# Transposing a chunk's attention output one iteration later in a fused linear-attention and feed-forward kernel

### What does this kernel compute?

```python
def _attn_ref(q, k, v, alpha):            # q, k, v, alpha: (4, 8, 768, 48), float32
    for t in range(S):
        state = alpha[:, :, t, :, None] * state + np.einsum('bhd,bhe->bhde', k[:, :, t], v[:, :, t])
        y[:, :, t] = np.einsum('bhd,bhde->bhe', q[:, :, t], state)
    return y

def _moe_ref(x, w_in, w_out):             # (384 -> 2048 -> 384)
    h = x @ w_in
    sp = np.where(h > 20.0, h, np.log1p(np.exp(np.minimum(h, 20.0))))
    return (h * np.tanh(sp)) @ w_out

def _moe2_ref(x, w_in, w_out):            # (384 -> 2048 -> 384)
    h = np.maximum(x @ w_in, 0.0)
    return h * h @ w_out

x = attn_out.transpose(0, 2, 1, 3).reshape(B * S, H * D)
return _moe2_ref(_moe_ref(x))
```

### What does the change do?

Two stages of a chunk go one iteration later: PE's transposes of y from step 4 to step 5 (still at the end of the iteration), and the copies into x_hi on ACT and x_lo on DVE from step 5 to step 6 (still at the start of the iteration). The work, the instructions, the buffers and the semaphores stay as they are, and so do chunks 0 to 3, which are done before the loop.

```diff
@@ tensor, main loop @@
                 if (s := chunk_at(it, 2)) is not None:
                     att_scores(s)
-                if (s := chunk_at(it, 4)) is not None:
+                if (s := chunk_at(it, 5)) is not None:
                     att_transpose_y(s)
@@ scalar, main loop @@
                 if m == LAG and n > 0:
                     read_acc(n - 1)
-                if (s := chunk_at(it, 5)) is not None:
+                if (s := chunk_at(it, 6)) is not None:
                     att_x(s)
```

### Where does the old version spend its time?

The page is one execution under the profiler, slowest core; times in us unless marked ns, Lnnn a source line. Parts: engine busy times, 40 slices in busy tenths (PEclk is TensorE's granted clock), DMA queues, the critical chain, the costliest instruction groups (busy, mean ns, idle before and its releaser), DMA issues.

```text
span 974.3 us, 13181 instructions
## 1 busy us (share of the span) xinstructions
PE 942.4 (97%) x4772; PEld 784.6 (81%) x4772; DVE 647.9 (66%) x1118; ACT 444.6 (46%) x797; POOL 196.5 (20%) x169
## 2 busy tenths in 40 slices
PE   7889989999999999999999899999999999999998
PEld 7777778888888888888887677888888888888886
DVE  8879998888888888878868995534334333343332
ACT  2345556565655666566566553232232232322322
POOL 2434332222222222222234463300000000000000
PEclk9689999999999999999999999999999999999999
DMA  7523111111211131123003123010010010000000
GB/s 259 176 76 106 41 41 52 63 41 42 73 47 45 41 105 42 41 73 106 1 1 130 33 65 98 1 55 11 1 66 0 1 65 1 32 2 0 33 1 33
DMA packets 24193, 51.18 MB, mean 53 GB/s; under 512 B 2112, under 2 KB 9280, under 8 KB 24128
## 3 DMA queue, kind: packets, MB, share of 16 engines
q1 hardware_dynamic: 24128, 50.34, 15.5%
HBM read 40.89 MB, written 9.44 MB: 52 GB/s over the span
## 4 chain that ended last, share of the span: by engine, by line
PE 79%; DVE 12%; issue 4%; ACT 4%; DVEq 0%; POOL 0%; ACTq 0%; POOLq 0%
PE acc_ps L311 34%; PE up_ps L294 12%; PE up_ps L296 11%; PE up_ps L295 11%; PE bank_a L270 3%; PE bank_a L248 2%; DVE g L524 2%; DVE wout_hi L553 2%; ACT g_hi L387 1%; DVE e L511 1%; PE bank_b L276 1%; DVE win_hi L553 1%; PE bank_a L262 1%; DVE kk L447 1%; DVE qq L463 1%
## 5 line engine op out<-in xcount | busy, mean ns | idle before, releaser
L532 DVE TENSOR_TENSOR g_lo<-g,g_hi 128x512 fp32r<-128x512 f32 x192 | 132.3, 689 | 236.8 <-ACT g_hi L387 236.5
L369 ACT ACTIVATE h<-up_ps 128x512 f32<-128x512 f32 x192 | 114.6, 597 | 363.6 <-PE up_ps L296 363.5
L311 PE MATMUL acc_ps<-g_hi,wout_hi 128*128 128x512 f32 x576 | 227.8, 395 | 7.7 <-ACT res L397 4.2
L294 PE MATMUL up_ps<-x_hi,win_hi 128*128 128x512 f32 x576 | 230.5, 400 | 1.2 <-DVE x_lo L505 1.2
L296 PE MATMUL up_ps<-x_hi,win_lo 128*128 128x512 f32 x576 | 226.5, 393 | 0.0
L295 PE MATMUL up_ps<-x_lo,win_hi 128*128 128x512 f32 x576 | 226.2, 393 | 0.0
L311 PE MATMUL acc_ps<-g_hi,wout_lo 128*128 128x512 f32 x576 | 224.5, 390 | 0.0
L311 PE MATMUL acc_ps<-g_lo,wout_hi 128*128 128x512 f32 x576 | 224.3, 389 | 0.0
L618 POOL TENSOR_TENSOR e<-e,r 128x512 f32<-128x512 f32 x96 | 123.7, 1289 | 357.9 <-ACT r L382 357.9
L311 PEld LDWEIGHTS acc_ps<-g_hi,wout_hi 128*128 128x128 f32 x576 | 108.1, 188 | 35.5 <-DVE g_lo L532 7.2
L296 PEld LDWEIGHTS up_ps<-x_hi,win_lo 128*128 128x128 f32 x576 | 109.3, 190 | 23.7
(11 more groups left out here) (78 smaller groups left out, 862.9 us busy)
## 6 DMA issues: line engine op xcount, KB each, us to landing
att_in<-alpha SPq DMA_DIRECT2D x24, 256.0 KB, 2.9
att_in<-k SPq DMA_DIRECT2D x24, 256.0 KB, 3.6
att_in<-q SPq DMA_DIRECT2D x24, 256.0 KB, 4.3
stage<-w_in SPq DMA_DIRECT2D x8, 768.0 KB, 6.6
stage<-w_out SPq DMA_DIRECT2D x8, 768.0 KB, 4.7
att_in<-v SPq DMA_DIRECT2D x24, 192.0 KB, 2.4
mid_dram<-res SPq DMA_DIRECT2D x6, 768.0 KB, 5.5
att_in<-mid_dram SPq DMA_DIRECT2D x6, 768.0 KB, 5.6
```

What stands on the lines that cost most here:

```text
L294: pe.matmul(bank, win_hi[:, c, w], x_hi[:, n % 2, c, :], start=(c == 0), stop=False)
L311: last = pe.matmul(acc_ps[c][:, :], a, b, start=(m == 0 and i == 0), stop=(m == MT - 1 and i == 2))
L369: act.activation(h[:, it % HSLOT, :], up_ps[it % 2][:, :], func).then_inc(h_ready, 1)
L532: dve.tensor_tensor(g_lo[:, it % GSLOT, :], g[:, it % 2, :], g_hi[:, it % GSLOT, :].bitcast(F32), ALU.subtract).then_inc(glo_ready, 1)
```

### How long did it take before?

| what | value |
| --- | --- |
| time, median of 3 runs | 980.33 us (974.11 to 981.46) |
| profiled execution, its own time | 976.03 us |
| its span in the trace | 974.3 us |
| mean granted TensorE clock | 0.981 of full speed |
| PE busy | 942.4 us (97% of the span), 4772 instructions |
| DVE busy | 647.9 us (66%), 1118 instructions |
| ACT busy | 444.6 us (46%), 797 instructions |
| POOL busy | 196.5 us (20%), 169 instructions |

### Faster or slower?

The kernel now needs 0.96% more time.

The changed kernel takes 987.52 us (median of 4 runs, 986.68 to 987.76) against 978.16 us of the kernel before (median of 4 runs, 974.11 to 981.46): a ratio of 1.0096, 95% interval 1.0067 to 1.0125, so slower by 9.4 us. The profiled execution took 986.68 us, with a span of 984.9 us and a mean granted clock of 0.974.

What follows compares the result with a forecast made beforehand. PE was taken to bound the kernel, busy 83.47 of 84 us in the fourth tile. Boundaries 7.4 us, first tile about -3 and +2 to 4: some 6 us, from 980.3 to 986 us, 8 times in 10 between 979 and 992.

Steps and rivals of the forecast that it cites:

- The size of a boundary wait: At each of the last four tile boundaries PE idles about 1.85 us for x_lo; the four cost 7.4 us.
- Its cause: At the fifth tile's end ACT finishes its last operation at 496.87 us, then x_hi takes 0.49 us and x_lo 0.56 us.
- The first tile: Four waits for y, 10.0 us: 2 to 4 us gained, at most 5; the boundary after it may cost 2 to 4.
- The reading that DVE is the limit: In the first tile's stretch DVE is busy 80.99 of 86 us, so at most 5 us can come back.
- What the forecast denied: Later tiles show no such wait for y; nothing gives the loss back later, since PE has no other wait to shorten.
- The addition: Whole kernel: 7.4 us, plus about -3 and +2 to 4 for the first tile, taken as some 6 us.
- The strongest way to the other side: First tile gains its full 5 us, DVE and ACT catch up, boundary stalls only 1 us each: about 979 us.

### Why was the prediction right, and by which terms?

The main cause of the measured loss (987.52 against 978.16 us, 9.4 us) is the wait at the tile boundaries: the last chunk of a tile is now transposed and copied right where the next tile needs it. Moved alone, those five of the twenty chunks made the kernel slower by 7.2 us (986.31 against 979.1 us); with the fifteen others moved and those five left, it was 2.9 us faster (976.2 us; ratio 0.9978, interval up to 1.0002). Some 2 us of the 9.4 us are not the change's at all, but an uneven start.

- The size of a boundary wait. The forecast was that PE would stand 1.85 us at each of the last four boundaries, until ACT had ended its iteration and made x_hi (0.49 us) and DVE x_lo (0.56 us). The profile after shows waits of 1.5 us, but the four tiles that end in these boundaries were longer by 1.78 to 1.84 us with the last chunk late, whether the other chunks were late too or not. The term was right, and the two numbers agree: the wait in the list begins at the modelled end of the last transpose, 504.84 us, while PE could have issued the next matmul 0.24 us after the start of the transposes, at 504.59 us; it issued it at 506.37 us, 1.78 us later.
- Its cause. The sum put the wait down to ACT, busy with its last gate operation when PE is done. In the profile after ACT does start x_hi right behind it. With the transposes left in place and only the copies later the wait was 1.9 us, so the place of the copies alone makes it; with the copies left in place and only the transposes later 1.2 us remained, the bare chain of transposes and two copies. So ACT's order adds only 0.3 us to a chain that costs 1.2 us by itself. Both halves of the change reach the boundary, and undoing one does not help.
- The first tile. The forecast was a gain of about 3 us from the four waits for y (10.0 us), bounded by a DVE that is busy for 94% of that stretch, and a boundary of 2 to 4 us that takes it back. In one set of profiles the fifteen other chunks (three of them with their stages in this tile) gained 1.2 to 1.5 us, about half of the forecast, and the last one lost 2.3 to 2.6 us, within it: 1.1 us net. A second pair of profiles, with three more warm-up matmuls in both kernels, has 3.8 us net there, so the net loss of this tile is known only as 1 to 4 us. The reading that DVE is the limit was right, and the waits show it: 10.0 us for y before, and 1.1 us for y plus 9.1 us for x_lo after, 10.2 us. A wait on an engine that sets the pace moved to another place, it did not go.
- What was not in the forecast, inside the first tile: it is not DVE's own work alone that makes it late. With DVE's 16 weight copies given to ACT the first boundary wait fell from 6.1 to 4.7 us, with POOL's weight subtractions all but left out it fell to 2.1 us, with both to the 1.5 us of the other boundaries.
- What the forecast denied, outside it: it said that PE has no other wait to shorten, so that nothing comes back later. But the later place of the other chunks gains 0.3 to 0.6 us in each of tiles 2 to 4, 1.5 us in all. PE's waits for the copies of the accumulators from 170 to 500 us are 2.0 us before and 2.4 us with only the last chunks late, and 0.5 us both in the kernel after and with only the fifteen others late. The sizes fit; that the two are the same was not tested apart.
- The addition. 7.4 us for four boundaries, 3 us less and 2 to 4 us more make 6.4 to 8.4 us, and not the "some 6 us" that the forecast took, 986 us. Added up as written it would have said 987 to 989 us.
- What was missing in the sum: the start. The profile after begins its loop 3.8 us later than the profile before, with the same instructions up to there, because the granted clock was at its lower level from 10 to 20 us. That is no part of the change: with three more warm-up matmuls the changed kernel began its loop at 50.0 us and took 983.1 us, the kernel before 975.7 us. The forecast of 6 us is to be held against this 7.4 us; the measured 9.4 us holds some 2 us of an uneven start.

That 987.5 us came so near 986 us is in part luck. The forecast started from 980.3 us, the median of three runs of which two have times of the slow start (980.33 and 981.46 us); by their mean clocks all four runs of the kernel after had it too, so like was compared with like. Inside the loop, four boundaries at 1.8 us (7.2 us), 1.5 us back in tiles 2 to 4 and 1 to 4 us for the first tile make 7 to 10 us; the 1.5 us that the forecast denied and the first tile that it took for nearly even stand against each other. The strongest way to the other side, the first tile gaining its 5 us and the boundaries costing 1 us each, failed in both parts: the gain was 1.2 to 1.5 us, the boundaries 1.8 us.

### What carries over to other kernels?

Before a stage is moved later in a software pipeline, look for the one item of each round whose result the next round waits for: the fifteen chunks with an iteration of slack gained from it (up to 0.6 us a tile behind the first), and the five without lost 1.8 us each, the first of them more. A wait for an engine that hardly idles is not slack to be recovered by reordering; most of it comes back at the next meeting point, here 10.0 us as 10.2 us (8.1 us where the last chunk of the tile kept its place). Work taken off that engine (16 small copies given to ACT made the kernel before 5.8 us faster), or off the one that holds it up, shortens it. Where the profiled starts of two kernels differ before the first changed instruction, compare marks inside the loop, and see by a second profile how well each of them repeats.

### What did the runs show of the hardware that was not expected?

POOL's instructions hold up those of DVE that run beside them. The product into kept (one form, 128x384, reading two tensors in SBUF) over the whole kernel before, as minimum, median and maximum in ns:

```profile
L480 DVE TENSOR_TENSOR kept<-state,total x20: 544/1652/1666, 14.4 to 475.0; 128x384 f32<-128x384 f32 x20
```

It takes 0.54 to 0.56 us in five places, where POOL does nothing or starts after it, 1.40 us in one, and 1.65 to 1.67 us in the other 14, each time started 0.03 to 0.05 us behind POOL's product into e, as here:

```profile
209.62 1.29 POOL L618 TENSOR_TENSOR e<-e,r 128x512 f32<-128x512 f32 x1 [5.74 <-ACT r L382]
209.67 1.65 DVE L480 TENSOR_TENSOR kept<-state,total 128x384 f32<-128x384 f32 x1
```

POOL ends at 210.91 us, DVE at 211.32 us, 0.41 us later, so most of the 0.54 us that it takes alone lies behind POOL's end. The Trainium skill, SBUF — State Buffer, section "Who interferes with whom", says that a DVE instruction with two SBUF inputs contends with a GpSimd (POOL) instruction that reads SBUF, that the ports they share are an exclusive lock, and that the order of issue decides which of the two is held up. By that rule a busy share of 94% for DVE holds time in which it only stands; the trace agrees, with 1.65 against 0.54 us.

The clock has its price behind a long wait. Windows of the kernel after about its first boundary:

```profile
138.00:144.60 6.60, 0.49 (x4) 0.25 (x4) 6.27 (x13) 3.11 (x6) 1.81 (x2) 0.86 0.33 100
144.60:149.40 4.80, 4.80 (x11) 3.80 (x12) 0.74 (x1) 0.55 (x2) 0.32 (x1) 0.50 0.09 30
149.40:154.00 4.60, 4.60 (x34) 3.60 (x33) 3.61 (x6) 2.89 (x6) 1.27 (x1) 0.99 0.00 0
```

After 6.1 us of waiting the granted clock was 0.50, its lower level of 1.2 GHz, for the next 4.8 us, in which a 512-column matmul started every 0.43 us instead of every 0.23 us: 11 of them, some 2 us more. Waiting in one piece of 6.1 us is dearer than the same time in pieces of 1.5 us, behind all four of which the clock stayed at 1.00. Pieces of 1.9 us, in the version with only the copies later, lie between: the clock fell to 0.66 to 0.70 over the five microseconds behind three of four, and the tiles with these were 3.2 to 3.8 us longer than in the kernel before, against 2.0 us where the clock stayed up.
